# Moving the last batch's statistics, normalization and stores to earlier quads, and reordering SyncE's queue

### What does this kernel compute?

```python
def _moe_ref(x, w_in, w_out):
    h = x @ w_in
    r = np.maximum(h, 0.0)
    g = r * r
    return g @ w_out

def _moe2_ref(x, w_gate, w_val, w_out, rms_g):
    rms = np.sqrt(np.mean(x * x, axis=-1, keepdims=True) + 1e-06)
    xn = x / rms * rms_g
    g = xn @ w_gate
    silu = g * (1.0 / (1.0 + np.exp(-g)))
    val = xn @ w_val
    return silu * val @ w_out
```

### What was edited?

Within the second stage, the sum of squares of the last batch on TensorE goes from quad 3 to quad 1, its variance on VectorE and the square root on ScalarE from quad 4 to quad 2, the reciprocals from quads 5 and 6 to 3 and 4, the norms from quads 8 and 9 to 6 and 7, and the two stores of the normalized batch from quad 11 to quad 6. In SyncE's queue the stores of a quad's products, and these two stores, now stand ahead of that quad's load of raw weights and of w3.

```diff
@@ sync
                 if q == NQ - 2:
                     load_a(0)
                     load_a(2)
+                if q >= 1:
+                    store_a(q - 1)
+                if q == 6:
+                    store_xn(B - 1, 0)
+                    store_xn(B - 1, 1)
                 if FIRST_Q[TURN] + 2 <= q < FIRST_Q[TURN] + 2 + GQ:
                     load_raw(GQ + q - FIRST_Q[TURN] - 2)
                 if k == len(SETS) - 1 and 2 <= q - FIRST_Q[k] < 2 + W3_PARTS:
                     load_w3(q - FIRST_Q[k] - 2)
-                if q >= 1:
-                    store_a(q - 1)
-                if q == LAST_Q[1]:
-                    store_xn(B - 1, 0)
-                    store_xn(B - 1, 1)
@@ scalar
-                if q == 4:
+                if q == 2:
                     act.wait_ge(read_dve, first_read(B, False) + 2)
                     nc.scalar.activation(ssq[:, :], ssq[:, :], ACT.Sqrt).then_inc(std_done, 1)
@@ vector
-                if q in (5, 6):
-                    recip(B, 2 * (q - 5))
-                    recip(B, 2 * (q - 5) + 1)
-                if q in (8, 9):
+                if q in (3, 4):
+                    recip(B, 2 * (q - 3))
+                    recip(B, 2 * (q - 3) + 1)
+                if q in (6, 7):
                     for c in range(KC):
-                        norm(B, q - 8, c)
+                        norm(B, q - 6, c)
@@ tensor
-                if q == 3:
+                if q == 1:
                     last_squares()
```

### What did one profiled run look like?

One profiled execution on the slowest core, in us unless ns is written; L12 is line 12 of the kernel. 1 busy time (PEld: TensorE's weight loads), 2 busy tenths in 40 slices (PEclk: granted clock), 3 DMA queues, 4 the chain that ended last, 5 costly groups with the idle time before them and its releaser, 6 DMA issues.

```text
span 1773.0 us, 29073 instructions
## 1 busy us (share of the span) xinstructions
PE 1746.1 (98%) x10704; PEld 1628.2 (92%) x10704; DVE 985.1 (56%) x1671; ACT 615.0 (35%) x1145; POOL 469.3 (26%) x423
## 2 busy tenths in 40 slices
PE   7999999999999999999999999999999999999999
PEld 6999999999999999999998889988899998888887
DVE  7865757657567576575566564456554455322320
ACT  5533434334343333343344332334333233221220
POOL 5611101110111101110346554446455431000000
PEclk9999999999999999999999999999999999999999
DMA  6310211202111112020121222333222236343341
GB/s 223 123 57 28 83 35 62 70 30 68 49 50 62 50 42 69 28 83 8 56 78 67 75 101 91 108 124 98 80 80 87 97 115 209 119 139 122 122 140 48
DMA packets 98019, 149.76 MB, mean 84 GB/s; under 512 B 7760, under 2 KB 62544, under 8 KB 97872
## 3 DMA queue, kind: packets, MB, share of 16 engines
q1 hardware_dynamic: 97872, 147.82, 25.1%
HBM read 100.60 MB, written 47.19 MB: 83 GB/s over the span
## 4 chain that ended last, share of the span: by engine, by line
PE 94%; DVE 2%; issue 1%; POOL 1%; ACT 1%; DMA 0%; SPq 0%; ACTq 0%; DVEq 0%; POOLq 0%
PE bank L1408 16%; PE bank L1410 15%; PE bank L1409 15%; PE bank L1565 9%; PE bank L1567 9%; PE bank L1566 9%; PE bank L1613 6%; PE bank L1611 6%; PE bank L1612 6%; PE bank L1469 2%; PE bank L1484 1%; DVE glo L1232 0%; DVE g L1227 0%; DVE x L1220 0%; DMA vn_alone<-in_v 0%
## 5 line engine op out<-in xcount | busy, mean ns | idle before, releaser
L1408 PE MATMUL bank<-xhi,W 128*128 128x288 f32 x1024 | 312.0, 305 | 4.1 <-issue 3.4
L1565 PE MATMUL bank<-TR,SW 128*128 128x460 f32 (+1 forms) x840 | 311.1, 370 | 5.0 <-DVE gap L1309 4.2
L1567 PE MATMUL bank<-TR,SW 128*128 128x460 f32 (+1 forms) x840 | 310.4, 369 | 0.0
L1566 PE MATMUL bank<-TR,SW 128*128 128x460 f32 (+1 forms) x840 | 310.2, 369 | 0.0
L1408 PE MATMUL bank<-ghi,W 128*128 128x288 f32 x1024 | 303.0, 296 | 4.4 <-DVE glo L1232 4.3
L1410 PE MATMUL bank<-glo,W 128*128 128x288 f32 x1024 | 302.2, 295 | 0.0
L1409 PE MATMUL bank<-ghi,W 128*128 128x288 f32 x1024 | 302.1, 295 | 0.0
L1410 PE MATMUL bank<-xlo,W 128*128 128x288 f32 x1024 | 301.8, 295 | 0.0
L1409 PE MATMUL bank<-xhi,W 128*128 128x288 f32 x1024 | 301.7, 295 | 0.0
L1227 DVE TENSOR_TENSOR g<-r 128x288 f32<-128x288 f32 x256 | 133.8, 523 | 222.6 <-ACT r L947 221.7
L947 ACT ACTIVATE r<-bank 128x288 f32<-128x288 f32 x256 | 105.1, 411 | 439.0 <-PE bank L1410 433.9
(11 more groups left out here) (136 smaller groups left out, 2717.7 us busy)
## 6 DMA issues: line engine op xcount, KB each, us to landing
AR<-a_scratch SPq DMA_DIRECT2D x54, 512.0 KB, 3.7
xst<-xn_scratch SPq DMA_DIRECT2D x16, 920.0 KB, 5.1
a_scratch<-late SPq DMA_DIRECT2D x48, 230.0 KB, 2.0
xn_scratch<-x SPq DMA_DIRECT2D x16, 576.0 KB, 3.4
out<-ost SPq DMA_DIRECT2D x36, 256.0 KB, 4.6
kt<-in_k SPq DMA_DIRECT2D x28, 320.0 KB, 3.7
wstA<-in_wA SPq DMA_DIRECT2D x16, 512.0 KB, 3.6
kT<-in_kT SPq DMA_DIRECT2D x28, 288.0 KB, 2.9
```

The costliest lines, as they stand in the source:

```text
L1408: nc.tensor.matmul(out_, w_hi, x_hi_, start=start, stop=False)
L1565: nc.tensor.matmul(ps[:, 0:w], w_hi, xh[:, c], start=opens and c == 0, stop=False, skip_group_check=True)
L1566: nc.tensor.matmul(ps[:, 0:w], w_lo, xh[:, c], start=False, stop=False, skip_group_check=True)
L1567: last = nc.tensor.matmul(ps[:, 0:w], w_hi, xl[:, c], start=False, stop=c == 1, skip_group_check=True)
```

### How long did it take before?

| what | value |
|---|---|
| time, median of 3 (lowest, highest) | 1773.56 us (1772.51, 1774.7) |
| profiled execution: its time, its span | 1774.7 us, 1773.0 us |
| busy share of the span: TensorE, VectorE, ScalarE, GpSimd | 98%, 56%, 35%, 26% |
| TensorE's granted clock, second stage | 1.00 |
| second stage (quads), third stage, from the trace | 941.5 to 1473.4, 1473.4 to 1773 us |
| longest TensorE wait from 941.5 us on | 4.2 us in one piece, before a T2 product, for VectorE line 1309 (value1) |
| DMA from issue to landing, median | xst 5.1 us (920 KB), w3 part 5.0 us (768 KB), xn store 3.4 us (576 KB) |

### What was predicted before the run?

The prediction took TensorE to bound the kernel where the change acts. Its terms, 0.2 + 3.4 + 9.7 + 0.7 = 14 us of added time, led to a forecast of 1787.5 us, range 1780 to 1796.

### Faster or slower?

Change in run time: +1.0%.

The changed kernel takes 1790.85 us (median of four runs, 1789.65 to 1795.25), against 1774.07 us for the kernel before on the same chip: a ratio of 1.010, 95% interval 1.0081 to 1.0119, or 16.8 us slower. The profiled execution took 1789.8 us.

The account below looks back on a forecast made before the run.

Parts of the forecast that it names:

- Statistics moved to quads 1 to 7: Quad 1: TensorE waits 4.3 us for the sum of squares, mostly swallowed by the 4.2 us gap behind; net 0.2 us.
- The way to a gain that the prediction named: Slack keeps both queue stops from TensorE and norms no longer collide with GpSimd: 1773.3 us; chance of faster 0.03.
- Stores of the normalized batch in quad 6: SyncE's queue stops in quad 6 for quad 7's norms, so the load of xst comes late; cost 3.4 us.
- w3 loads behind the store: Each w3 part leaves after the preceding store and ScalarE waits for it: 0.9 + 3.3 + 5.5 = 9.7 us over three quads.
- The loop: w3 load, ScalarE, VectorE, value and gate sums, product and store: 12 to 13 us against 8.7 a quad.
- The 0.7 us for the tiles of the last product: Start of the last product: its tiles load later, costing some 0.7 us more.
- Raw weight loads behind the store: Same loop with raw weights, about 9.5 us against 8.8; data wanted a quad later, so nothing counted.

### Why was the prediction right, and the term it left out?

The prediction was 1787.5 us, slower by 14, in a range of 1780 to 1796; measured was 1790.85, slower by 16.8. The main cause, as measured, is the order of SyncE's queue at the end of the second stage (its 60 steps are the quads): with the loads of w3, the weights of the last product, alone put behind the preceding quad's store, the kernel took 1783.99 us against 1774.07, that is 9.9 of the 16.8 us. The other parts, run in the same way, gave 2.7 us (raw weight loads behind the store), 3.6 us (the two stores of the normalized batch in quad 6, on top of the earlier norms) and 0.2 us (statistics and norms earlier). Together 16.5 us: the parts simply add.

- **Statistics moved to quads 1 to 7: predicted 0.2 us, measured 0.2.** The prediction saw that TensorE would stand 4.3 us for the sum of squares, and that a wait of 4.2 us stood about a quad behind it, ended by a VectorE weight split that does not depend on TensorE. The first wait (4.0 us in the trace) used up the second. VectorE and ScalarE had room for all the rest. The way to a gain that the prediction named did half come true: the eight norms no longer ran beside GpSimd's subtractions and took VectorE 3.6 us where they had taken 9.4. But TensorE had waited for none of them, so it gained nothing.
- **Stores of the normalized batch in quad 6: predicted 3.4 us, measured 3.6.** A store that waits in the queue for norms of the next quad holds back the load of the next tiles: with the stores it left 9.7 us later (1019.6 against 1009.9 us, in two runs that differ in nothing else). ScalarE stood 8.8 us for it, and TensorE 3.4 us; in the whole change 8.4 and 3.0 us.
- **w3 loads behind the store: predicted 10.4 us with the start of the last product, measured 9.9.** The store waits for the quad's product on GpSimd, the product for a sum on VectorE, the sum stands behind VectorE's split of w3, and the split waits for the load, which now waits for the store. The loop was put at 12 to 13 us against a quad of 8.7; the loads left 11.2, 11.5 and 12.5 us apart. So the mechanism was right, but the close figure is partly luck. The waits were overestimated: 0.9, 3.3 and 5.5 us were predicted, and with this part alone they were 0.2, 3.3 and 3.3. The 0.7 us for the tiles of the last product has nothing behind it, for no trace shows TensorE waiting for them; its wait at that place is for VectorE's value sum, the third one of the loop. The clock, which was left out, made up for both with about 3 us.
- **Raw weight loads behind the store: predicted 0, measured 2.7.** This is the step that failed: "its data is wanted a quad later, so I count nothing". The loop was sized rightly (9.5 us predicted; in the changed kernel GpSimd's sums started 9.4 to 9.7 us apart and at the last 10.6, against 8.8 for a quad). The slack was looked up at the wrong consumer. The split weights do have a quad to spare, but the products that GpSimd makes behind its weight sums free the buffer in which ScalarE puts a first product two quads later. In the kernel before, the last such product ended at 1237.3 us and ScalarE's copy began at 1238.67: 1.4 us of slack.

```profile
1236.11 1.20 POOL L847 TENSOR_TENSOR under<-under,over 128x464 f32<-128x464 f32 x1 [2.58 <-DVE over L1309]
...
1238.67 0.56 ACT L1022 ACTIVATE over<-bank 128x464 f32<-128x464 f32 x1 [1.26 <-PE bank L1567]
```

  Each round of the loop added 0.6 to 1.8 us of delay. With the raw weight loads alone behind the store, the copies waited up to 4.4 us in the end and TensorE stood in four quads.
- **The granted clock, left out.** The prediction had no term for it. After the waits of 3.0 and 4.9 us, TensorE ran for about 3.4 us each at the lower of its two levels (1.2 for 2.4 GHz). In the profiled executions that is 3.4 us of loss beside 13.3 us of new waits. The Trainium skill, in "TensorE: Matmul & The Clock Gate", section "What's actually happening", says that the clock falls after idling and that sustained work releases it again. By that rule a long wait of TensorE has a second price behind it. The traces agree for these two, with 4 us at a mean clock of 0.61 behind the wait of 3.0 us and at 0.66 around the end of that of 4.9 us; but not every wait had that price (last section).

What stays open is the exact share of the raw weight loads: the interval of that run reaches from 0.5 to 4.1 us. Each share also holds a price of the clock that differs from execution to execution (last section), by 1.8 us for the wait in quad 1 alone. The 0.3 us between the sum of the parts and the whole are within the scatter of the runs, and that they are so few is partly luck.

### What carries over to other kernels?

In an in-order queue, a store that waits for the current step's result must not stand ahead of a load that the same step's engines wait for: the store then closes a loop of load, split, product and store, and if its length passes that of a step, every step is as long as the loop once the slack is used up. Work out the loop's length, and look for its slack at each buffer that the delayed engine frees, not only at the data that it makes. Moving work of engines that nobody waits for gains nothing, and a new wait in front of one that ends at a fixed time may cost nothing.

### What did the runs show of the hardware that was not expected?

- After a wait of TensorE the clock does not fall every time. In the changed kernel a wait of 2.5 us that ended at 1474.26 left it at 1.00 in the stretches behind it, while one of 3.0 us that ended at 1027.95 was followed by 4 us at 0.61. The length of the wait alone does not decide it: in the first stage of the kernel before, a stop of 1.8 us that ended at 382.48 was followed by 4 us at 0.58. Nor is the price fixed. The kernel before, behind its wait of 4.2 us:

```profile
963.00:967.00 4.00, 3.16 (x9) 2.79 (x10) 3.23 (x7) 2.55 (x4) 3.07 (x3) 0.65 0.16 62
```

  Over the whole of this place, 941.5 to 967.4 us, here are the kernel before and then the run with the statistics and norms early alone, which has a wait of 4.0 us there:

```profile
941.50:967.40 25.90, 21.69 (x103) 19.30 (x102) 15.94 (x20) 11.89 (x18) 21.57 (x22) 0.94 0.15 52
941.50:967.40 25.90, 21.86 (x98) 19.54 (x97) 13.92 (x18) 10.90 (x16) 19.36 (x20) 0.87 0.18 56
```

  What is missing to 1.00 is 1.6 us in the one and 3.4 us in the other. The two runs in which only the loads of w3, or only those of raw weights, go behind the store keep the wait of 4.2 us and also have 0.87. So the same kind of wait cost 1.6 or 3.4 us of clock.

- Two splits of weights on VectorE took 2.09 us for the pair when GpSimd was idle or nearly so, and 5.68 us when they met GpSimd's subtraction on xst. Two lines of the changed kernel's timeline, VectorE and GpSimd:

```profile
1245.75 5.68 DVE L1275 TENSOR_TENSOR SW<-SW,SW 128x896 fp32r<-128x896 f32 x2
```

```profile
1245.32 5.17 POOL L810 TENSOR_TENSOR xst<-xst 128x920 f32<-128x920 f32 x2
```

The Trainium skill, in "SBUF — State Buffer", section "SBUF: two separate sides", says that a VectorE operation with two inputs in SBUF and a GpSimd operation that reads SBUF take a shared pair of ports in turn, each for a whole instruction. The trace agrees: from the first start (1245.32) to the last end (1251.43) pass 6.1 us, where the two splits alone take 2.09 us and two such subtractions 4.3 (2.17 us for one alone in the kernel before), 6.4 us in sum. So the engines hardly worked at the same time. In the kernel before, the splits began 1.9 us behind the start of the same subtractions instead of 0.4, and took 4.26 us.
